# Attention thresholds of a fused attention and mixture-of-experts kernel from two lists of 288 pairwise larger and smaller scores

## What was changed

The scores of a row are taken in pairs (n and n + 288). VectorE forms the larger of each pair (`larger`), GpSimd the smaller one, by adding the two as integers and subtracting the larger (`smaller`). The 32 largest of the 288 larger scores and the 16 largest of the 288 smaller scores are found by MAX8 and MATCH_REPLACE8 over 288 elements: per head four and three operations on the first list, two and one on the second. The threshold is the largest of 17 minima: each of the larger list's 16th to 32nd, taken from the 32nd upward, with the smaller list's entry of rank 0 (a very large constant) to 16. The program of TensorE is unchanged; in it the next step's scores stand ahead of the values' product, in both kernels.

```diff
+            def smaller(u):                                     # GpSimd
+                pool.wait_ge(s["scores_copied"], u + 1)
+                first, second = (SS[:, u % 3, :, g * HALF:(g + 1) * HALF].bitcast(I32) for g in range(2))
+                if u >= 1:
+                    pool.wait_ge(s["tops_done"], tops_at(u - 1, "lo", 1, 2))
+                nc.gpsimd.tensor_tensor(LO[:].bitcast(I32), first, second, ALU.add).then_inc(s["sums_done"], 1)
+                pool.wait_ge(s["sums_done"], u + 1)
+                pool.wait_ge(s["tops_done"], tops_at(u, "larger"))
+                nc.gpsimd.tensor_tensor(LO[:].bitcast(I32), LO[:].bitcast(I32), HI[:].bitcast(I32),
+                                        ALU.subtract).then_inc(s["smaller_done"], 1)
...
             for st in range(LOOP):
                 if 0 <= st - 1 < NS:
                     consts(st - 1)
+                if st < NS:
+                    smaller(st)
                 if 0 <= st - 2 < NS:
                     denominators(st - 2)
...
-            def top_op(u, i, op):
-                rnd = op // 2
-                top = TOP[:, u % 3, i, rnd * 8:rnd * 8 + 8]
-                src = SS[:, u % 3, i, :] if op < 2 else WK[:, i, :]
+            def larger(u):                                      # VectorE
+                dve.wait_ge(s["scores_copied"], u + 1)
+                at_least(dve, s["smaller_done"], u)
+                V.tensor_tensor(HI[:], SS[:, u % 3, :, 0:HALF], SS[:, u % 3, :, HALF:S], ALU.max).then_inc(s["tops_done"], 1)
+            def high_op(u, i, op):
...
+                src = HI[:, i, :] if op < 2 else HL[:, i, :]
                 if op % 2 == 0:
                     V.max(top, src).then_inc(s["tops_done"], 1)
                 else:
-                    V.match_replace(WK[:, i, :], top, src, NEG).then_inc(s["tops_done"], 1)
+                    V.match_replace(HL[:, i, :], top, src, NEG).then_inc(s["tops_done"], 1)
+            def low_op(u, i, op):
+                top = LT[:, i, 1 + op // 2 * 8:9 + op // 2 * 8]
+                if op == 0:
+                    dve.wait_ge(s["smaller_done"], u + 1)
...
+                if op % 2 == 0:
+                    V.max(top, LO[:, i, :]).then_inc(s["tops_done"], 1)
+                else:
+                    V.match_replace(LO[:, i, :], top, LO[:, i, :], NEG).then_inc(s["tops_done"], 1)
+            def thresholds(u):
+                dve.wait_ge(s["tops_done"], tops_at(u, "lo", 1, 2))
+                V.tensor_tensor(LS[:], TOP[:, u % 3, :, TOPK - 1:LOW - 2:-1], LT[:], ALU.min).then_inc(s["tops_done"], 1)
+                dve.wait_ge(s["tops_done"], tops_at(u, "lesser"))
+                V.tensor_reduce(TOP[:, u % 3, :, TOPK - 1], LS[:], AX.X, ALU.max).then_inc(s["tops_done"], 1)
...
+                if st < NS:
+                    larger(st)
                 for op in range(7):
                     for i in range(2):
                         if st < NS:
-                            top_op(st, i, op)
+                            high_op(st, i, op)
                         if op == 2 and i == 1 and 0 <= st - 2 < NS:
                             reciprocals(st - 2)
+                    if op >= 4 and st < NS:
+                        for i in range(2):
+                            low_op(st, i, op - 4)
...
+                if st < NS:
+                    thresholds(st)
```

More of the change, by code:

```diff
@@ L104, with top_order, tops_at @@
 MOE_FILLS = NF + BLOCK
-def tops_at(u, i, op):
-    return 14 * u + 2 * op + i + 1
+def top_order():
+    order = ["larger"]
+    for op in range(2 * TOPK // 8 - 1):
+        order += [("hi", i, op) for i in range(2)]
+        if op >= 4:
+            order += [("lo", i, op - 4) for i in range(2)]
+    return {key: n + 1 for n, key in enumerate(order + ["lesser", "threshold"])}
+TOP_ORDER = top_order()
+LOW = TOPK // 2
+def tops_at(u, *key):
+    return len(TOP_ORDER) * u + TOP_ORDER[key if len(key) > 1 else key[0]]
 def y_fill(t):
@@ L194, in build @@
         SS = sb("scores", [P, 3, 2, S], stack=att)
-        WK = sb("scores_left", [P, 2, S], stack=att)
+        HI = sb("larger_scores", [P, 2, HALF], stack=att)
+        HL = sb("larger_left", [P, 2, HALF], stack=att)
+        LO = sb("smaller_scores", [P, 2, HALF], stack=att)
+        LT = sb("low_tops", [P, 2, LOW + 1], stack=att)
+        LS = sb("lesser", [P, 2, LOW + 1], stack=att)
         TOP = sb("tops", [P, 3, 2, TOPK], stack=att)
@@ L225, in build @@
         names = ("ld_win ld_wout ld_wg const_ready small_filled small_emptied scores_done scores_copied "
-                 "tops_done consts_done below_done masked_done exps_done den_done rden_done probs_ready probsT_done "
+                 "sums_done smaller_done tops_done consts_done below_done masked_done exps_done den_done rden_done probs_ready probsT_done "
                  "probsT_copied dense_filled dense_emptied reduced_done cos_done gated_done late_filled late_emptied "
@@ L352, in _ @@
             const(pool.memset(table_init[:, :, 1], 0))
+            const(pool.memset(LT[:, :, 0:1], -NEG))
             const(pool.iota(table_init[:, :, 0], [[0, ROWS // P]], base=NOBODY, channel_multiplier=0))
@@ L357, in consts @@
             def consts(u):
-                pool.wait_ge(s["tops_done"], tops_at(u, 1, 6))
+                pool.wait_ge(s["tops_done"], tops_at(u, "threshold"))
                 at_least(pool, s["exps_done"], 2 * (u - 2))
@@ L655, in _ @@
             V = nc.vector
-            def top_op(u, i, op):
-                rnd = op // 2
-                top = TOP[:, u % 3, i, rnd * 8:rnd * 8 + 8]
-                src = SS[:, u % 3, i, :] if op < 2 else WK[:, i, :]
+            def larger(u):
[3 more added lines that the diff above has]
+            def high_op(u, i, op):
+                top = TOP[:, u % 3, i, op // 2 * 8:op // 2 * 8 + 8]
                 if op == 0:
-                    if i == 0:
-                        dve.wait_ge(s["scores_copied"], u + 1)
+                    dve.wait_ge(s["tops_done"], tops_at(u, "larger"))
                     at_least(dve, s["consts_done"], u - 2)
                 else:
-                    dve.wait_ge(s["tops_done"], tops_at(u, i, op - 1))
+                    dve.wait_ge(s["tops_done"], tops_at(u, "hi", i, op - 1))
+                src = HI[:, i, :] if op < 2 else HL[:, i, :]
                 if op % 2 == 0:
@@ L670, in top_op @@
                 else:
-                    V.match_replace(WK[:, i, :], top, src, NEG).then_inc(s["tops_done"], 1)
+                    V.match_replace(HL[:, i, :], top, src, NEG).then_inc(s["tops_done"], 1)
[4 more added lines that the diff above has]
+                else:
+                    dve.wait_ge(s["tops_done"], tops_at(u, "lo", i, op - 1))
+                if op % 2 == 0:
+                    V.max(top, LO[:, i, :]).then_inc(s["tops_done"], 1)
+                else:
+                    V.match_replace(LO[:, i, :], top, LO[:, i, :], NEG).then_inc(s["tops_done"], 1)
[4 more added lines that the diff above has]
+                V.tensor_reduce(TOP[:, u % 3, :, TOPK - 1], LS[:], AX.X, ALU.max).then_inc(s["tops_done"], 1)
             def reciprocals(u):
```

## The computation

```python
B, H, S, D = 4, 8, 576, 64
scores = (q @ k.transpose) * D ** -0.5
kth = np.partition(scores, -32, axis=-1)[..., -32:-31]   # the 32nd largest of each row of 576
scores = np.where(scores >= kth, scores, -1e9)
attn = softmax(scores); x = attn @ v                    # x: 2304 tokens x 512
h = x @ w_in; y = (h * np.cos(h)) @ w_out                # 512 -> 2048 -> 512
out = top-1 of 8 experts, relu(y @ w1[e]) @ w2[e], times two gates
```

## Where the time went without the edit

| | |
|---|---|
| median of 3 runs | 1315.28 us |
| the profiled execution, its time | 1316.91 us |
| its span | 1314.7 us |
| granted TensorE clock, mean | 0.968 |
| TensorE busy | 1218.7 us, 93% |
| VectorE busy | 854.0 us, 65% |
| ScalarE busy | 620.7 us, 47% |
| GpSimd busy | 548.8 us, 42% |

### Its profile

One profiled execution on the slowest core, in us unless ns is written; L12 is line 12 of the kernel. 1 busy time (PEld: TensorE's weight loads), 2 busy tenths in 40 slices (PEclk: granted clock), 3 DMA queues, 4 the chain that ended last, 5 costly groups with the idle time before them and its releaser, 6 DMA issues. The chain is left out here.

```text
span 1314.7 us, 17489 instructions
## 1 busy us (share of the span) xinstructions
PE 1218.7 (93%) x5746; PEld 773.4 (59%) x5747; DVE 854.0 (65%) x1690; ACT 620.7 (47%) x1032; POOL 548.8 (42%) x622
## 2 busy tenths in 40 slices
PE   2558999999999999999999998995899999999996
PEld 1446758758658567577686585773444444444443
DVE  7999998899999999999989997052111111111110
ACT  3455775766776867757758667240011111111110
POOL 2444664563654845646536547135111112111120
PEclk9877999999999999999999999997899999999998
DMA  9000011000011000010100000030441434341000
GB/s 361 5 9 16 9 48 38 28 9 17 19 38 49 19 24 17 5 41 20 57 17 9 17 1 1 16 129 17 165 145 41 170 148 150 130 173 32 23 6 0
DMA packets 31625, 73.02 MB, mean 56 GB/s; under 512 B 5658, under 2 KB 5658, under 8 KB 31040
## 3 DMA queue, kind: packets, MB, share of 16 engines
q1 hardware_dynamic: 25984, 62.43, 13.3%
q0 software_dynamic: 5568, 9.65, 2.3%
HBM read 64.55 MB, written 11.45 MB: 58 GB/s over the span
## 5 line engine op out<-in xcount | busy, mean ns | idle before, releaser
L669 DVE MAX8 tops<-scores_left 128x8 f32<-128x576 f32 x432 | 304.2, 744 | 0.0
L367 POOL TENSOR_TENSOR probs<-scores,probs 128x576 f32<-128x576 f32 x144 | 216.9, 1529 | 98.3 <-ACT probs L478 98.3
L923 PE MATMUL dense_banks<-weights,h_T 128*128 128x512 f32 x512 | 234.8, 602 | 9.1 <-POOL h_T L387 9.1
L912 PE MATMUL dense_banks<-x_T,weights 128*128 128x256 f32 x1024 | 235.4, 383 | 0.6 <-ACT x_T L512 0.4
L671 DVE MATCH_REPLACE8 scores_left<-tops,scores_left 128x576 f32<-128x576 f32 x288 | 211.3, 740 | 0.0
L912 PEld LDWEIGHTS dense_banks<-x_T,weights 128*128 128x128 f32 x1024 | 190.7, 191 | 26.8 <-issue 2.0
L1060 PE MATMUL dense_banks<-weights,expert_h_T 128*128 x400 | 183.8, 592 | 0.0
L1041 PE MATMUL score_banks<-weights,x_gathered_T 128*128 x400 | 182.8, 600 | 1.0 <-DVE x_gathered_T L817 1.0
L923 PEld LDWEIGHTS dense_banks<-weights,h_T 128*128 128x128 f32 x512 | 92.8, 191 | 107.2 <-issue 93.2
L822 DVE COPY expert_h_T<-dense_banks 128x512 f32<-128x512 f32 x25 | 17.3, 692 | 186.2 <-PE dense_banks L1051 186.2
L862 PE MATMUL score_banks<-k_T,q_T 64*128 64x288 f32 x512 | 91.0, 478 | 45.3 <-ACT probs_T L500 29.8
(11 more groups left out here) (149 smaller groups left out, 1456.2 us busy)
## 6 DMA issues: line engine op xcount, KB each, us to landing
weights<-in_moe_w SPq DMA_DIRECT2D x16, 2048.0 KB, 11.3
k_T<-in_k_T SPq DMA_DIRECT2D x16, 320.0 KB, 3.2
v_rows<-in_v_blocks SPq DMA_DIRECT2D x16, 320.0 KB, 3.3
y_rows<-y_rows_sb SPq DMA_DIRECT2D x18, 256.0 KB, 2.0
q_T<-in_q_tiles SPq DMA_DIRECT2D x16, 256.0 KB, 3.4
weights<-in_moe_w_in SPq DMA_DIRECT2D x1, 4096.0 KB, 17.2
weights<-in_moe_w_out SPq DMA_DIRECT2D x1, 4096.0 KB, 24.6
q_T_blocks<-in_q_mixed SPq DMA_DIRECT2D x2, 512.0 KB, 3.4
```

Source lines behind the costliest of these rows:

```text
L367: nc.gpsimd.tensor_tensor(ex, SS[:, u % 3, i, :], ex, ALU.subtract).then_inc(s["masked_done"], 1)
L669: V.max(top, src).then_inc(s["tops_done"], 1)
L912: last = MM(HO[:, f % 2, 0:BT], win[:, kd, f * P:(f + 1) * P], XT[:, m % 2, kd, :], start=kd == 0, stop=kd == KD - 1)
L923: last = MM(HO[:, t, :], HS[:, f, t * P:(t + 1) * P], wout[:, f, :], start=f == 0, stop=f == NF - 1)
```

## Forecast, written ahead of the run

VectorE was taken to bound the early steps, with another ring nearly as long, and TensorE everything from 200 us on; 1315.3 - 3 (early steps) + 12 (later gates), less a little for slack, gave 1322 us, range 1307 to 1336.

## On the chip

The edit cost 2.0% of the run time.

| | before | after |
|---|---|---|
| median | 1315.22 us (4 runs) | 1342.19 us (4 runs, 1338.95 to 1344.24) |
| ratio to before | | 1.0201, 95% interval 1.0179 to 1.0224 |
| the profiled execution: its time, its span | 1316.91, 1314.7 us | 1338.95, 1336.8 us |
| first matmul of the dense blocks (TensorE) | 114.9 us | 115.8 us |
| last product with the values | 844.1 us | 869.0 us |

The kernel became slower by 27 us, over twice the forecast loss of 7, and outside the forecast range of 1307 to 1336 us. The profiled execution is the quickest of the four; its span is 22.1 us over that of before. The loss arises between the first dense matmul and the end of the attention: that stretch is 24.0 us longer, what stands ahead of it 0.9 us, and what follows is 2.8 us shorter.

A forecast was written before the change was run, and what follows sets the result against it.

The forecast's parts named there:

- forecast loss of 7: Whole kernel: from 1315.3 us to a predicted 1322 us; slower was given a chance of 0.63.
- the stage: From 200 us on TensorE is busy 197.89 of 200 us, so only what makes it wait costs or gives time.
- Each of about ten early steps gains 0.3 us: -3 us: Before the dense stage, VectorE-bound steps of 9.7 us, limited also by another ring, gain 0.3 us each: -3 us.
- The forecast's prices of the operations: VectorE: MAX8 and MATCH_REPLACE8 pitches fall from 0.655 and 0.72 us to some 0.36 and 0.42 us.
- The forecast's bound of 9.35 us for a step: Early steps: relu waits only 0.35 us for constants; the rest of ScalarE's round with TensorE takes 9.35 us.
- "waits" within 9.2 us: VectorE's step: 7.6 us of list operations, pairwise maximum 0.7, threshold operations 0.4 and waits, near 9.2 us.
- That VectorE is 0.8 us earlier at the second gates of a block: Step of the second gates: VectorE being 0.8 us earlier is subtracted from the gates' delay.
- The other part of the forecast's sum: Second gates: GpSimd's new operations add 2.9 us, less 0.6 us of wait for the relu.
- The forecast's sum: Second gates: 2.9 us less 0.6 less 0.8, so 1.5 us later, all on TensorE, in eight blocks.
- forecast +12: Dense blocks: second gates 1.5 us later, all of it on TensorE, over eight blocks: +12 us.
- the case of engines holding each other up: GpSimd's operations and VectorE's two-input ones delay each other, as where masking took 4.84 us instead of 2.79: slower yet.
- The faster outcome that the forecast named as its rival: VectorE's saving grows, the blocks' 1.4 us gates' wait goes, early steps save 5 us: about 1302 us; faster: 0.22.

## Afterwards

### Why the prediction was wrong

The direction was right, and so was the stage: TensorE is the limit once the dense layers run, and it waits for gates that GpSimd makes at the end of its step. The loss was 27 us and not 7.

**The main cause.** It is a wait that the forecast did not have. GpSimd works in order, and the change put its two operations (2.9 us, up to 5 where they meet VectorE's) ahead of the denominators, an operation of 0.21 us that VectorE's reciprocals wait for in the middle of its own step. VectorE, now quicker, arrives 3.2 us into its step, where with its old program it came at 4.1 us; the denominators come at 3.7 us, and in 200 to 800 us it stood for them 45.9 us in 45 waits, where before it was 1.4 us in 2. This took VectorE's saving away, and the gates, which follow from its thresholds, came later. With the denominators put first, and nothing else touched, the kernel took 1318.24 us instead of 1342.19. With only the reciprocals moved behind later operations it took 1326.12, so 16 of those 24 us go with VectorE's wait alone. The order also decides where GpSimd's subtraction meets VectorE's reduction (3.35 us in a block's fifth step, 1.40 with the denominators first) and how TensorE's wait is split; what each of these two is worth was not measured by itself.

**"Each of about ten early steps gains 0.3 us: -3 us"** failed. The early step became 9.95 us instead of 9.70, and the dense layers began 0.9 us later. The forecast's prices of the operations were right: MAX8 and MATCH_REPLACE8 on 288 elements come at a pitch of 0.36 and 0.43 us, and without the wait the step is 9.05 us. The forecast's bound of 9.35 us for a step, by the round through ScalarE and TensorE, was wrong too: with the wait gone, the dense layers began at 108.9 us, 6 us earlier than before. The prediction reckoned "waits" within 9.2 us and set no time for the denominators, though the program shows that the reciprocals wait for them and that they stand behind the new operations; laid out from the step's start, 0.2 + 1.4 + 1.4 us and what lies between gives 3.5 us against VectorE's 3.

**That VectorE is 0.8 us earlier at the second gates of a block** failed in the same way. VectorE's fifth step took 15.4 us up to the constants, where it had been 15.1. In it `larger`, the pairwise maximum, was stretched from 0.75 to 1.88 us by GpSimd's gates of the step before, and 0.88 us went on the wait for the denominators. The other part of the forecast's sum held: from the constants to the gates it is 8.1 us instead of 5.6, 2.5 more, where 2.3 were forecast. In the typical block TensorE's wait went from 1.42 to 3.44 us. With GpSimd's two operations added to the kernel before, with no change to VectorE's program, the loss was 15.5 us. The forecast's sum without VectorE's 0.8 us gives eight times 2.3, some 18 us, which is near, but the loss was not made as forecast: the waits for the gates grew by 9.3 us only, and the matmuls that read them by 7.9 us. In the same way it is partly luck that the kernel with the denominators first, at 1318.24 us, is near the forecast 1322: its early steps gain 6 us and not 3, and between 200 and 800 us TensorE waits 4.9 us for the gates and 9.7 us for the turned probabilities, of which the forecast said nothing.

**A term was missing: TensorE's clock.** Behind a wait of 3.4 us eight matmuls took 5.40 or 6.71 us in some blocks and 3.70 in others, and the mean granted clock of 400 to 600 us fell from 1.00 to 0.97. Over the profiled execution that is 6.4 us of busy time (234.8 to 241.2), and in a slower execution 9.4. With the denominators first, the waits of a block are 1.8 and 1.25 us, and these matmuls take 233.5 us.

In sum, for the profiled execution: +0.9 us up to the first dense matmul (forecast -3), then +24.0 us to the end of the attention (forecast +12), and -2.8 us in the routing and the experts, which the change does not touch; together 22.1. The 24.0 us are 15.1 of waits for the gates, 6.1 of longer busy time of TensorE (all of its matmuls) and 2.8 of its other waits. The direction, to which the forecast gave a chance of 0.63, came true. The range was too narrow at its top: it had no room for the wait at the reciprocals or for the lower clock, and the case of engines holding each other up was named without a time.

**The faster outcome that the forecast named as its rival** (1302 us, if VectorE's saving made the wait for the gates go) was real as well, but not with GpSimd's operations in place: with both of them left out VectorE's new program takes 1304.27 us. With GpSimd keeping out of the two gate steps (VectorE takes a minimum there, 0.67 us) and the denominators first, the same idea gives 1305.24 us, a ratio of 0.9925 (0.9908 to 0.9943).

### What to carry to other kernels

When work moves to an engine with spare time, look for small results behind it in that engine's program order which a busy engine waits for in the middle of its step, and lay both out from the step's start: an average of 42% busy says nothing of that, and here the place of one operation of 0.21 us was worth 24 us. Making an engine quicker also moves its own waits forward, so a result that used to be in time may not be. Place moved work by step: the same minimum on VectorE was worth -5 us in the fourth step of the block and +6 us in the fifth.

### What the runs showed of the hardware

VectorE and GpSimd hold each other up where VectorE reads two tensors. GpSimd's subtraction of 2x288 elements takes 1.40 us alone and 3.35 us beside VectorE's SCALAR_TENSOR_TENSOR; `larger` takes 0.75 us alone and 1.88 us where it meets GpSimd's gates; a constant operation of 0.20 us takes 0.64 us beside `larger`, and 2.24 us beside the SCALAR_TENSOR_TENSOR:

```profile
437.81 2.51 DVE L737 SCALAR_TENSOR_TENSOR reduced_h<-reduced_h,h_T 128x2048 f32<-128x2048 int32 x1
438.13 2.24 POOL L378 TENSOR_TENSOR top_consts<-tops,top_factors 128x4 f32<-128x4 f32 x1
```

There GpSimd's operation on four elements ended with VectorE's. (It is of the kernel with the denominators first; the relu, and with it the next scores, waited for it.) MAX8 and MATCH_REPLACE8 over 288 elements, with one input, took 0.43 to 0.46 us each in the whole of the changed kernel, whatever GpSimd did. The Trainium skill says in "SBUF — State Buffer", section "Who interferes with whom", that a VectorE instruction with two SBUF inputs contends with a GpSimd instruction that reads SBUF, and that the pair of ports they share is an exclusive lock; the rows here agree (2.24 us for four elements).

GpSimd's integer add and subtract on 128x576 take 1.40 us each when undisturbed, the same as its floating-point subtraction of that size (2.79 us for two).

The clock of TensorE can fall behind a wait in one block and not in the next, though the wait is the same. In one execution of the changed kernel:

```profile
376.60 3.70 PE L980 MATMUL dense_banks<-weights,h_T 128*128 128x512 f32 x8 [3.45 <-POOL h_T L416]
...
563.27 6.71 PE L980 MATMUL dense_banks<-weights,h_T 128*128 128x512 f32 x8 [3.46 <-POOL h_T L416]
```

After 3.45 us of idleness eight matmuls took 3.70 us once, and after 3.46 us 6.71 us; the granted clock was 0.66 in the 10 us from 560 us on. Behind waits for the gates of up to 1.43 us eight matmuls took 3.7 us in all of the profiles; behind waits of 1.57 to 1.59 us, in one kernel, 3.70 us three times and 5.40 us once. What decides between the two was not tried.
